# Scores and routers of the first two chunks moved among the products of H, and half of the down weights converted on GpSimd

## The edit

The scores of chunks 0 and 1, and the first router of chunk 0, are issued by every engine between the 32 products of H (the `EARLY` tables), so that steps -4 and -3 no longer exist by themselves. In steps -2 and -1 the router's tasks stand behind units of the pass (the `FILL` tables). Down weights 6, 7, 5 and 4 of layer two are converted by GpSimd, in three operations each, from a buffer `spare` of their own; ScalarE and VectorE keep weights 0 to 3. The up weights of layer one get four buffers in place of two, two of them in `hhi` and `hlo`, and the loads stand in another order. TensorE waits for the down weights at the end of step -1.

```diff
         ytb = sb("ytb", [P, 4 * CW], f16)[:, :]
         E4T = sb("E4T", [P, E_N * EW], f16)[:, :]
-        hhi, hlo = (sb(n, [P, UP * CT], f16)[:, :] for n in ("hhi", "hlo"))
+        halves = [sb(n, [P, 2 * F], f16) for n in ("hhi", "hlo")]
+        hhi, hlo = (a[:, 0:UP * CT] for a in halves)
+        spare = sb("spare", [P, 2, F])
         yT = sb("yT", [P, CT])[:, :]
...
         W1B_FROM = 3
+        POOL_W2B = (6, 7, 5, 4)
+        W2B_FROM = 1
+        def w1a_raw(e):
+            return (stage[:, 0, :], stage[:, 1, :], *(a[:, :].bitcast(f32) for a in halves))[e % 4]
+        def w2b_raw(e):
+            return spare[:, e % 2, :] if e in POOL_W2B else w2s[:, e % 2, :]
+        def w2b_turn(k):
+            e = k // 4 - W2B_FROM
+            return e if k % 4 == 3 and 0 <= e < NE - len(POOL_W2B) else None
+        ACT_EARLY = {11: (4,), 16: (8,), 17: (11,)}
+        DVE_EARLY = {2: (2, 3, 4), 14: (5, 6), 15: (7,), 16: (8, 9), 20: (10,), 21: (11, 12)}
+        PE_EARLY = {10: (0,), 13: (5,), 18: (8,)}
+        ACT_FILL = {NF + 1: (4,), NF + 5: (8, 11)}
+        DVE_FILL = {NF: (1,), NF + 1: (2,), NF + 2: (3,), NF + 3: (4,), NF + 4: (5, 6, 8, 9), NF + 5: (7,),
+                    NF + 7: (10, 11, 12)}
+        PE_FILL = {NF + 3: (5,), NF + 6: (8,)}
+        def filling(tasks, places):
+            return {u: [task for k in keys for task in tasks.get(k, ())] for u, keys in places.items()}
         def half(i):
...
-            sp_step(-4)
-            for e in range(NE):
+            def load_w1a(e):
                 if e < 2:
                     sp.wait_ge(s["w_lo_ready"], e + 5)
-                else:
-                    sp.wait_ge(s["g_product"], 4 * (e - 1))
-                sp.dma_start(stage[:, e % 2, :], w1a[e, :, :]).then_inc(s[f"w_loaded{e % 2}"], 16)
+                if e >= 4:
+                    sp.wait_ge(s["g_product"], 4 * (e - 3))
+                sp.dma_start(w1a_raw(e), w1a[e, :, :]).then_inc(s[f"w1a_loaded{e}"], 16)
+            def load_w2b(e):
                 if e < 2:
                     sp.wait_ge(s["w_lo_ready"], e + 7)
-                else:
+                elif e < 4:
                     sp.wait_ge(s["w2b_lo_ready"], e - 1)
-                sp.dma_start(w2s[:, e % 2, :].rearrange("p (f c) -> p f c", c=C), w2b[e, :, :].rearrange("(f p) c -> p f c", p=P)).then_inc(
-                    s[f"w2b_loaded{e % 2}"], 16)
+                elif POOL_W2B.index(e) >= 2:
+                    sp.wait_ge(s["w2b_steps"], 3 * (POOL_W2B.index(e) - 1))
+                sp.dma_start(w2b_raw(e).rearrange("p (f c) -> p f c", c=C),
+                             w2b[e, :, :].rearrange("(f p) c -> p f c", p=P)).then_inc(s[f"w2b_loaded{e}"], 16)
+            load_w2b(6)
+            load_w2b(7)
+            load_w1a(2)
+            load_w1a(3)
+            sp.wait_ge(s["x_stored0"], 16)
+            load(0)
+            load_w1a(0)
+            load_w1a(1)
+            for slot in range(XT_N):
+                sp.wait_ge(s[f"x_stored{slot}"], 16 * len(range(slot, NQ, XT_N)))
+            load_w2b(0)
+            load_w2b(1)
+            turn(0)
+            sp.wait_ge(s["chunk_scores"], 1)
+            load(1)
+            load_w1a(4)
+            load_w2b(5)
+            load_w2b(4)
+            load_w1a(5)
+            load_w2b(2)
+            load_w1a(6)
+            load_w2b(3)
+            sp.wait_ge(s["chunk_scores"], 2)
+            load(2)
+            load_w1a(7)
+            turn(1)
             sp.sem_inc(s["out_free"], 1)
-            for c in range(-3, NCH):
+            for c in range(-1, NCH):
                 sp_step(c)
             store(NCH - 1)
...
             for m in (ytb,):
                 nc.gpsimd.memset(m[:, :], 0.0).then_inc(s["pads_cleared"], 1)
-            def gp_step(c):
+            def convert_down(e):
+                hi, lo, a = high_low(gp, "w2", W2B, e, w2b_raw(e))
+                k = 3 * POOL_W2B.index(e)
+                gp.wait_ge(s[f"w2b_loaded{e}"], 16)
+                nc.gpsimd.tensor_scalar(w2b_raw(e), w2b_raw(e), S_W, None, ALU.mult).then_inc(s["w2b_steps"], 1)
+                gp.wait_ge(s["w2b_steps"], k + 1)
+                nc.gpsimd.tensor_copy(hi, a).then_inc(s["w2b_steps"], 1)
+                gp.wait_ge(s["w2b_steps"], k + 2)
+                nc.gpsimd.tensor_tensor(lo, a, hi, ALU.subtract).then_inc(s["w2b_steps"], 1)
+            def gp_step(c, between=()):
                 l2, l1, ry, rx, xq = parts(c)
                 p, t = c + 3, c + 1
                 if rx:
...
                     gp.wait_ge(s["e4_hi_ready"], p + 1)
                     nc.gpsimd.tensor_tensor(E4[0:TQ, :, 2:4, :], ex[:, :, :].unsqueeze(2).to_broadcast([TQ, TJ, 2, M]),
                                             E4[0:TQ, :, 0:2, :], ALU.subtract).then_inc(s["e4_ready"], 1)
+                for e in between:
+                    convert_down(e)
                 if ry:
...
-            all_steps(gp, gp_step)
+            gp_step(-4)
+            convert_down(6)
+            convert_down(7)
+            gp_step(-3, (5,))
+            gp_step(-2, (4,))
+            all_steps(gp, lambda c: None if isinstance(c, int) and c == -2 else gp_step(c))
...
-                    e = (k - NB) // 4
-                    act.wait_ge(s[f"w2b_loaded{e % 2}"], 16 * (e // 2 + 1))
-                    hi, _lo, a = high_low(act, "w2", W2B, e, w2s[:, e % 2, :])
-                    nc.scalar.activation(hi, a, ACT.Copy, scale=S_W).then_inc(s["w2b_hi_ready"], 1)
-            act.wait_ge(s["pads_cleared"], 1)
+            def high_down(e):
+                act.wait_ge(s[f"w2b_loaded{e}"], 16)
+                hi, _lo, a = high_low(act, "w2", W2B, e, w2b_raw(e))
+                nc.scalar.activation(hi, a, ACT.Copy, scale=S_W).then_inc(s["w2b_hi_ready"], 1)
             npas = act.alloc_register("act_pass")
...
                         tk = tasks(lambda: before + 1)
                         n = l1 + l2
                         first = 0 if l2 else NF
+                        if l1 and not l2:
+                            tk = filling(tk, ACT_FILL)
+                            tk[15] = [lambda: load_flags(c)]
+                        elif l1 and (rx or ry):
+                            tk[14] = [lambda: load_flags(c)]
                         run(tk, range(first))
...
             act.sem_inc(s["result_ready"], 1)
+            one, two = act_step(-4, True), act_step(-3, True)
+            for k in range(NB + 4 * NE):
+                high_g(k)
+                if k == NB - 1:
+                    run(one, [11])
+                if k >= NB:
+                    run(two, ACT_EARLY.get(k - NB, ()))
+                    if w2b_turn(k - NB) is not None:
+                        high_down(w2b_turn(k - NB))
+            act.wait_ge(s["pads_cleared"], 1)
+            load_flags(-3)
             all_steps(act, act_step)
...
+            def low_down(e):
+                v.wait_ge(s["w2b_hi_ready"], e + 1)
+                hi, lo, a = high_low(v, "w2", W2B, e, w2b_raw(e))
+                nc.vector.scalar_tensor_tensor(lo, a, S_W, hi, ALU.mult, ALU.subtract).then_inc(
+                    s["w2b_lo_ready"], 1)
             npas = v.alloc_register("dve_pass")
...
                         first = 0 if l2 else NF
-                        run(tasks, range(first))
+                        late = dict(tasks)
+                        if l1 and not l2:
+                            late = {0: tasks[0], **filling(tasks, DVE_FILL)}
+                            late[15] = late[15] + [lambda: load_flags(c)]
+                        elif joint and l1:
+                            late[14] = [lambda: load_flags(c)]
+                        run(late, range(first))
                         if k:
-                            late = dict(tasks)
-                            if joint and l1:
-                                late[14] = [lambda: load_flags(c)]
                             units(v.snap(npas, min_val=0, max_val=1 << 20) * NF, range(first, first + k * NF), late)
                             v.reg_add(npas, npas, k)
...
                     step(False)
+            one, two = dve_step(-4, True), dve_step(-3, True)
+            for k in range(NB + 4 * NE):
+                low_g(k)
+                if k == 0:
+                    run(one, (8, 9))
+                if k >= NB:
+                    run(two, DVE_EARLY.get(k - NB, ()))
+                    if w2b_turn(k - NB) is not None:
+                        low_down(w2b_turn(k - NB))
             v.wait_ge(s["g_ready"], NB + 4 * NE)
+            load_flags(-3)
             all_steps(v, dve_step)
...
             nc.tensor.transpose(SM[:, 0:NB * M], hsc[:, :], ident[0:NB * M, 0:NB * M]).then_inc(s["pe_setup_steps"], 1)
             pe.wait_ge(s["dve_setup_steps"], D_HT)
-            for k in range(NB):
+            def h4_products(k):
                 mm(gbank(k)[:, 0:C], sel[:, k, :, :].rearrange("k r m -> k (r m)"), hsc[:, :], start=True, stop=True)
```

(82 more changed lines are left out.)

## What the kernel has to compute

```python
B, N, m, C = 2, 11456, 32, 128           # E, F = 8, 1024
def mab(q, kv):
    s = scale * (q @ kv.transpose(0, 2, 1))
    a = np.exp(s - s.max(-1, keepdims=True))
    a /= a.sum(-1, keepdims=True) + 1e-09
    return a @ kv
h = mab(I, x)
x = mab(x, h)                            # (22912, 128) from here on
# first layer: logits = normalised x @ normalised expert_emb.T / tau
# second layer: logits = x @ w_gate + modality_bias[modality_id]
# both: expert_idx = argmax(logits), gate_w = its softmax probability
for e in range(E):
    mask = expert_idx == e
    h = np.maximum(x[mask] @ w1[e], 0.0)
    out[mask] = gate_w[mask, None] * (h @ w2[e])
```

## Baseline

| | before |
|---|---|
| median of the runs | 1049.81 us |
| profiled execution, its span | 1051.1 us, 1049.3 us |
| PE, DVE, ACT, POOL busy | 970.1, 760.9, 669.2, 202.8 us |
| 115 to 130 us: PE, DVE, ACT busy, clock | 13.19, 14.22, 11.14 us of 15, 1.00 |
| 145 to 160 us: PE, DVE, ACT busy, clock | 3.58, 6.41, 3.43 us of 15, 0.50 |
| 160 to 175 us: PE, DVE, ACT busy, clock | 10.41, 10.90, 7.26 us of 15, 0.84 |
| 260 to 280 us: PE, DVE, ACT busy, clock | 19.94, 15.44, 13.57 us of 20, 1.00 |

### Its profile

One profiled execution on the slowest core, in us unless ns is written; L12 is line 12 of the kernel. 1 busy time (PEld: TensorE's weight loads), 2 busy tenths in 40 slices (PEclk: granted clock), 3 DMA queues, 4 the chain that ended last, 5 costly groups with the idle time before them and its releaser, 6 DMA issues.

```text
span 1049.3 us, 27216 instructions
## 1 busy us (share of the span) xinstructions
PE 970.1 (92%) x6367; PEld 501.6 (48%) x6367; DVE 760.9 (73%) x2221; ACT 669.2 (64%) x1622; POOL 202.8 (19%) x437
## 2 busy tenths in 40 slices
PE   7676827899999999999999999999999999999886
PEld 5454313455555555555555555555555555555443
DVE  4675946587787877878778787787877878778564
ACT  5553734566766666666666666666666666667553
POOL 6770012111111111111111111111111111111100
PEclk9796967999999999999999999999999999999899
DMA  9995721101101011010110101101011010110000
GB/s 343 387 391 202 223 49 33 26 26 32 43 25 49 25 35 39 25 49 25 39 35 25 49 25 40 34 25 49 25 40 34 25 49 25 41 33 25 18 23 22
DMA packets 66552, 70.99 MB, mean 68 GB/s; under 512 B 33326, under 2 KB 55638, under 8 KB 65225
## 3 DMA queue, kind: packets, MB, share of 16 engines
q1 hardware_dynamic: 66505, 70.41, 21.7%
HBM read 40.81 MB, written 23.55 MB: 61 GB/s over the span
## 4 chain that ended last, share of the span: by engine, by line
PE 87%; DMA 6%; DVE 3%; issue 2%; ACT 2%; POOL 0%; SPq 0%; ACTq 0%; DVEq 0%; POOLq 0%
PE y L1295 45%; PE up L1318 23%; PE up L1308 7%; DMA GW<-in_x 4%; PE y L1372 2%; PE TB L1334 1%; PE up L1234 1%; PE TB L1358 1%; PE SM L1346 1%; DMA wraw<-in_moe_w 1%; PE y L1188 1%; PE up L1155 1%; DMA E4T<-E 1%; PE y L1234 0%; PE TB L1144 0%
## 5 line engine op out<-in xcount | busy, mean ns | idle before, releaser
L878 DVE SCALAR_TENSOR_TENSOR hlo<-up,hhi 128x500 f16<-128x500 f32 x736 | 494.3, 672 | 175.6 <-ACT hhi L606 170.5
L606 ACT ACTIVATE hhi<-up 128x500 f16<-128x500 f32 x736 | 430.6, 586 | 218.9 <-PE up L1318 128.6
L1318 PE MATMUL up<-ytb,W1B 128*128 (+1 forms) x1104 | 274.8, 379 | 12.8 <-issue 10.4
L1295 PE MATMUL y<-hhi,W2A 128*128 128x500 f16 x736 | 217.7, 377 | 5.2 <-DVE hlo L878 5.2
L1295 PE MATMUL y<-hhi,GW 128*128 128x500 f16 x736 | 215.8, 375 | 0.4 <-DVE hlo L878 0.4
L1318 PEld LDWEIGHTS up<-ytb,W1B 128*128 x1104 | 108.3, 98 | 148.6 <-issue 39.2
L1308 PE MATMUL up<-E4T,GW 128*128 (+1 forms) x368 | 139.1, 381 | 0.0
L1295 PE MATMUL y<-hlo,W2A 128*128 128x500 f16 x368 | 138.7, 377 | 0.0
L1295 PE MATMUL y<-hlo,GW 128*128 128x500 f16 x368 | 137.5, 374 | 0.0
L1295 PEld LDWEIGHTS y<-hhi,W2A 128*128 x736 | 68.6, 98 | 73.7 <-issue 20.0
L1295 PEld LDWEIGHTS y<-hhi,GW 128*128 x736 | 66.4, 97 | 58.4 <-issue 8.3
(11 more groups left out here) (164 smaller groups left out, 1023.5 us busy)
## 6 DMA issues: line engine op xcount, KB each, us to landing
wraw<-in_moe_w SPq DMA_DIRECT2D x24, 512.0 KB, 5.1
xth<-x_turned SPq DMA_DIRECT2D x46, 250.0 KB, 2.8
out<-yout SPq DMA_DIRECT2D x46, 250.0 KB
GW<-in_x SPq DMA_DIRECT2D x10, 1024.0 KB, 10.6
x_turned<-GW SPq DMA_DIRECT2D x10, 1000.0 KB, 9.7
W1B<-in_moe_w SPq DMA_DIRECT2D x8, 512.0 KB, 11.1
x_turned<-GW SPq DMA_DIRECT2D x2, 750.0 KB, 6.3
GW<-in_x SPq DMA_DIRECT2D x1, 768.0 KB, 10.0
```

The lines of the kernel that those rows point to most:

```text
L606: nc.scalar.activation(hhi[:, (u % UP) * CT:(u % UP + 1) * CT], ups[u % UP][:, 0:CT], ACT.Relu).then_inc(s["hi_done"], 1)
L878: nc.vector.scalar_tensor_tensor(hlo[:, o:o + CT], ups[u % UP][:, 0:CT], 0.0, hhi[:, o:o + CT], ALU.max, ALU.subtract).then_inc(s["lo_done ...
L1295: ins = mm(y[:, 0:CT], W[:, bass.ds(woff + (fb * 2 * C + o), C)], h[:, k * CT:(k + 1) * CT], start=opens and fb == 0 and n == 0, stop=fb = ...
L1318: ins = mm(ups[k][:, 0:CT], W1B[:, bass.ds(woff + (wl * F + fb * P), P)], ytb[:, bass.ds(yoff + yl * CW, CT)], start=n == 0, stop=n == 2)
```

## Measured

The kernel now needs 0.95% less time.

The changed kernel takes 1040.33 us (median of 5 runs, 1037.12 to 1042.04) against 1049.81 us (5 runs, 1045.33 to 1051.11); the ratio is 0.9905, with a 95% interval of 0.9877 to 0.9933. It is 9.5 us faster. 1030 us was forecast, in a range of 1021 to 1038.

The account below looks back on a forecast made before the run. Ahead of the loop, VectorE (about 3.9 us an expert), then latency waits, were taken to bind. Cutting 50.2 us to 26.5 saves 23.7, less a stall of about 5: net 19 us, 1030 us, 8 in 10 between 1021 and 1038.

Parts of the forecast that it names:

- the sum behind the products: Last low part to step 0: about 10.5 + 12 + 4 = 26.5 us in place of 50.2, 23.7 us saved.
- their relief and the woven operations: VectorE in the products: loses four down weights, 4.9 us, gains some 20 small operations, 5 us; nothing in sum.
- The stall at the root: In the products: GpSimd converts weight 5 before chunk 0's root, due about 122 us, wanted near 115; stall about 5 us.
- The way into the loop: Behind step -1, ahead of step 0: about 4 us for the last flags and the loop's entry.
- The way to end slower: GpSimd's conversions and bulk loads delay both chunks' routers, TensorE falls to half clock; 1058 us; slower had chance 0.02.

Follow-up runs that it names:

- E4T: Not a run: a buffer named in the profile rows of the kernel before, written by DMA from E at 140.33 us (2.52 us) and 150.66 us (3.61 us).
- slack for the waiting tasks: On late GpSimd weights plus re-placed tasks in steps -2 and -1: TensorE's and ScalarE's woven tasks moved three to five products behind the VectorE task awaited; 1028.46 us.
- changed, new fill: Changed kernel with only the places of the router's tasks in steps -2 and -1 altered, GpSimd's conversions as they are; 1036.41 us, ratio 0.9855.

## Looking back

### Why the prediction was wrong

The direction was right, and so was the place: all of the gain lies between the products of H and the loop. The gain forecast was 19 to 20 us, the measured one is 9.5 us.

- **What failed is the sum behind the products, and it is the main cause of the miss.** It put step -2 at 10.5 us, step -1 at 12 us and the flags with the entry of the loop at 4 us, 26.5 us in all, from the last low part to step 0. The trace has 34.6 us, 8.1 us more: 15.2 us to step -1's first product, 13.3 us to its last one, 6.2 us of idle TensorE. The two steps were priced by one unfilled pass (8.0 us for eight units) plus 2.5 us, and VectorE's small operations were taken for nearly free. As the waits show, filling replaced one wait by another: in step -2 VectorE needs 9.7 us (144.2 to 153.8) for eight low parts and the 19 small operations between them, the last two down products wait for all eight, and the counts and flags, which before were made in mid-pass, come behind the last unit.
- **That filling gained nothing is shown by leaving it out.** With the weaving and GpSimd's weights kept and the two steps as before, the kernel took 1040.15 us, the changed kernel's 1040.33. The forecast had in effect booked some 6 us for it, 26.5 us in place of the 32.7 us that passed before from the router of chunk 1, at 154.3 us, to step 0. With the tasks at other units, so that counts and flags come earlier, the changed kernel took 1036.41 us, and from the last low part to step 0 it took 30.4 us in place of 34.6.
- **The main cause of the measured gain is the weaving.** It removes the two chunks' serial chains of scores, exponentials, transposes and roots, which before stood between the products and step -2's pass, from 136.9 to 159.7 us:

```profile
136.89 0.48 PE TB L1358 x12
...
140.33 2.52 DMA E4T<-E
...
144.94 1.05 POOL st L516
...
150.66 3.61 DMA E4T<-E
...
156.36 1.03 POOL st L516
...
159.69 0.66 DVE hlo L878
```

With the weaving and without the filling the stretch from the last low part to step 0 is 34.2 us in place of 50.2; with the filling and without the weaving it was 48.6 us, and the kernel took 1046.89 us, not clearly below the kernel before.
- **GpSimd's weights cost more than they gave.** The forecast called their relief and the woven operations even and booked a stall of 5 us for them. The products end 5.6 us later than before (142.4 against 136.8 us), but that the sizes agree is in part luck: with all down weights back on ScalarE and VectorE they still end at 139.1 us, so that 2.3 us come with the weaving and 3.3 us with GpSimd's weights. Without these weights the kernel took 1035.44 us, 4.9 us less. Between the two traces step 0 moves by 6.1 us, and 2.0 us of that are idle time of TensorE just ahead of step 0, which is not shown to be GpSimd's doing.
- **How the cost divides is only in part shown.** The stall at the root was forecast (a root at 122 us; it ended at 122.6): with the root ahead of the weight the products took 38.4 us in place of 40.6, the kernel 1038.43 us, a gain of some 2 us; but kernels with the same work up to there differ by as much (39.1 to 41.3 us). What was not foreseen: the cast of H takes 2.08 us in place of 0.20 beside GpSimd's subtraction, and from the copy of H ahead of it to the first product pass 5.1 us, against 2.8 us before and 3.2 us without GpSimd's weights. With the weights put behind the split of the exponentials it is 3.3 us, and the kernel took 1036.63 us.
- **The way into the loop was booked at about 4 us with the flags, and TensorE idled 6.2 us.** Before, the flags were ready 5.9 us ahead of the last down product's end and TensorE idled 3.18 us; in the changed kernel they come with that end. Late flags are not the whole reason: without the filling they were ready 5 us ahead and TensorE idled 4.35 us, and without weights on GpSimd they came with the last unit and it idled 4.20 us. The profile's DMA rows show what else goes on: two 16 KB transfers of instructions, here from 172.40 and 173.13 us, the second one 2.03 us long. In each of the fourteen traces step 0's first product begins 1.8 to 1.9 us behind the end of the second one, wherever that is. No run tried what sets their time.
- **The way to end slower** did not come about: TensorE did fall to a granted clock of 0.67 and 0.65 from 125 to 135 us behind the stall, but the stretch from 145 to 155 us, at 0.50 before, ran at 0.79 and 0.90.

With the router woven in, sparing VectorE down weights brought nothing to be seen: the products took 38.5 us with four weights on GpSimd, put late, and 38.3 us with none. Unwoven they were 2.8 us shorter than before, but there the four buffers for up weights came in with the weights on GpSimd, so the relief was not measured by itself. That the engines wait for each other in turn once the router is woven in is read from the waits and not shown by a run of its own: spreading the router did not shorten the products (39.8 us), and slack for the waiting tasks made them 0.9 us shorter, where kernels with the same work up to there differ by up to 2.2 us.

### What to carry to other kernels

Price a filled pass by the busiest engine's whole list, small operations included, and look where its result is wanted: a task moved behind the last unit takes its readers with it. Before a helper engine gets new work, list what waits behind it in its own queue, and which small operations of the other engines run beside it. When a change has three parts, take each away once; here the weaving gained all, the filling nothing as it was placed, and the helper's weights took 4.9 of the 14.4 us that the rest was worth. And where an engine idles with no instruction of the program to wait for, read the DMA rows of kind "instruction" in that stretch.

### What the hardware showed unexpectedly

A cast of 128 x 64 elements on VectorE took 2.08 us, and a tensor_scalar of 125 x 4 took 1.74 us, each to the end of a GpSimd subtraction that had begun ahead of it; alone they take 0.20 and 0.17 us. It cuts both ways: GpSimd's subtraction of 2.12 us took 2.98 us beside VectorE's low parts (118.59 us).

The way from new flags in memory to the first product of the loop takes 4.7 to 6.1 us where the flags come with or near the last unit, and 6.0 and 6.1 us in two traces of one program. In that time instructions are loaded. The ends of the second 16 KB transfer on DMA queue 8 and the starts of step 0, in us:

| kernel | second transfer | it ends | step 0 | between |
|---|---|---|---|---|
| before | 184.07, 1.08 | 185.16 | 187.03 | 1.88 |
| changed | 173.13, 2.03 | 175.16 | 177.03 | 1.87 |
| without the filling | 171.54, 2.06 | 173.60 | 175.41 | 1.81 |
| without weights on GpSimd | 168.12, 0.97 | 169.09 | 170.89 | 1.80 |
| changed, new fill | 171.04, 1.38 | 172.42 | 174.26 | 1.84 |

The other nine traces have 1.79 to 1.83 us between the two. That step 0 waits for this load is read from this agreement; no run moved the load by itself.
